# Sign products moved to GpSimd, key and query turning spread over the list steps, and two products of constants behind the lists

**Trace summary.** The page is one execution under the profiler, slowest core; times in us unless marked ns, Lnnn a source line. Parts: engine busy times, 40 slices in busy tenths (PEclk is TensorE's granted clock), DMA queues, the critical chain, the costliest instruction groups (busy, mean ns, idle before and its releaser), DMA issues.

```text
span 1185.3 us, 24807 instructions
## 1 busy us (share of the span) xinstructions
PE 1064.6 (90%) x9546; PEld 897.5 (76%) x9547; DVE 800.6 (68%) x1645; ACT 544.8 (46%) x929; POOL 445.1 (38%) x561
## 2 busy tenths in 40 slices
PE   4367998988989989989979999997999999999996
PEld 2246997977978878879968999995677777777774
DVE  6789999998889999999999999503422121221211
ACT  2376666576567676666676656621011111111110
POOL 0135455445345454454555445530411111111111
PEclk8598999988999999889999989997899999999998
DMA  6830000210011040000000000093132724421000
GB/s 139 260 79 2 1 9 1 49 34 22 14 28 28 2 95 1 15 1 9 9 15 1 14 2 2 8 344 117 46 128 79 266 78 152 159 78 35 34 35 4
DMA packets 81689, 70.94 MB, mean 60 GB/s; under 512 B 61935, under 2 KB 61935, under 8 KB 81586
## 3 DMA queue, kind: packets, MB, share of 16 engines
q1 hardware_dynamic: 77586, 58.26, 15.8%
q0 software_dynamic: 4000, 11.28, 2.8%
HBM read 60.08 MB, written 11.27 MB: 60 GB/s over the span
## 4 chain that ended last, share of the span: by engine, by line
PE 75%; DVE 6%; issue 5%; SPq 4%; ACT 4%; POOL 4%; DMA 0%; ACTq 0%; POOLq 0%; DVEq 0%
PE PM L1129 17%; PE SIX L1238 13%; PE PM L1245 10%; PE PM L1126 10%; PE SIX L1081 6%; PE SIX L1052 5%; PE SIX L1067 5%; DVE TOP L865 2%; PE SIX L1245 2%; DVE BIG L874 2%; PE PM L1144 1%; POOL P L530 1%; SPq L435 1%; SPq L447 1%; POOL XM L557 1%
## 5 line engine op out<-in xcount | busy, mean ns | idle before, releaser
L865 DVE MAX8 TOP<-BIG 128x8 f32<-128x576 f32 x576 | 405.7, 744 | 43.0 <-ACT BIG L680 42.9
L874 DVE MATCH_REPLACE8 BIG<-TOP,BIG 128x576 f32<-128x576 f32 x432 | 316.6, 738 | 0.0
L530 POOL TENSOR_TENSOR P<-BIG,P 128x576 f32<-128x576 f32 x144 | 202.7, 1430 | 150.8 <-ACT P L669 150.4
L1129 PE MATMUL PM<-XM,WMIX 128*128 128x128 f32 (+3 forms) x1728 | 226.8, 288 | 15.1 <-POOL XM L557 7.5
L1129 PEld LDWEIGHTS PM<-XM,WMIX 128*128 128x128 f32 x1728 | 214.6, 197 | 19.3 <-issue 7.1
L1001 DVE TENSOR_SCALAR WMIX<-SIX 128x512 f32<-128x512 f32 x22 | 15.2, 692 | 236.8 <-PE SIX L1238 236.8
L1126 PE MATMUL PM<-KSQ,WMIX 128*128 128x128 f32 (+3 forms) x1152 | 146.6, 283 | 0.5 <-ACT X1T L750 0.3
L1126 PEld LDWEIGHTS PM<-KSQ,WMIX 128*128 128x128 f32 x1152 | 139.4, 193 | 2.2 <-ACT X1T L750 0.5
L1245 PE MATMUL PM<-BIG,WMIX 128*128 x288 | 126.6, 592 | 0.0
L1081 PE MATMUL SIX<-BIG 128*64 128x65 f32 x2880 | 108.0, 234 | 15.9 <-ACT BIG L686 15.9
L1081 PEld LDWEIGHTS SIX<-BIG 128*64 128x64 f32 x2880 | 97.6, 147 | 25.4 <-ACT BIG L686 17.4
(11 more groups left out here) (127 smaller groups left out, 1130.7 us busy)
## 6 DMA issues: line engine op xcount, KB each, us to landing
BIG<-in_moe_w SPq DMA_DIRECT2D x16, 2048.0 KB, 13.1
x_rows<-XROW SPq DMA_DIRECT2D x24, 192.0 KB, 2.1
BIG<-in_k SPq DMA_DIRECT2D x32, 128.0 KB, 2.4
BIG<-in_q SPq DMA_DIRECT2D x32, 128.0 KB, 2.5
BIG<-in_v SPq DMA_DIRECT2D x32, 128.0 KB, 2.4
WMIX<-in_moe_w_k SPq DMA_DIRECT2D x1, 2048.0 KB, 8.7
WMIX<-in_moe_w_v SPq DMA_DIRECT2D x1, 2048.0 KB, 15.5
WMIX<-in_moe_w_r SPq DMA_DIRECT2D x1, 1024.0 KB, 10.8
```

The source lines that it names most:

```text
L530: nc.gpsimd.tensor_tensor(P[n % 2][:, t, :], SC[n % 3][:, t, :], P[n % 2][:, t, :], ALU.subtract).then_inc(sub_done, 1)
L865: nc.vector.max(TOP[:, n % 2, t, 8 * r:8 * r + 8], src[:, t, :]).then_inc(top, 1)
L874: nc.vector.match_replace(WK[:, t, :], TOP[:, n % 2, t, 8 * r:8 * r + 8], src[:, t, :], NEG).then_inc(top, 1)
L1129: last = nc.tensor.matmul(o, (wk if kind == "k" else wr)[:, c, f * 128:(f + 1) * 128], XM[:, at % 2, "kr".index(kind), c, 0:n], start=(c = ...
```

**Old kernel.**

| | us |
|---|---|
| median of 3 runs (1180.6 to 1188.14) | 1181.09 |
| the profiled execution | 1187.12 |
| its span | 1185.3 |

**Reference program.**

```python
# 4 batches, 8 heads, 576 tokens, head size 64
scores = scale * np.matmul(q, k.transpose(0, 1, 3, 2))
kth = np.partition(scores, -32, axis=-1)[..., -32:-31]      # the 32nd largest of each row
scores = np.where(scores >= kth, scores, -1e9) - row_max
attn = exp(scores) / (sum(exp(scores)) + 1e-9)
x = (attn @ v)                                # -> (4, 576, 512)

# first dense layer, tokens mixed with the one before them
xk = mu_k * x + (1 - mu_k) * x_prev;  xr = mu_r * x + (1 - mu_r) * x_prev
k = np.maximum(xk @ w_k, 0);  x1 = sigmoid(xr @ w_r) * (k * k @ w_v)

# second layer: 8 experts, each token goes to one, picked by argmax of x1 @ w_gate
# or kept from the token before by x1 @ w_local
out[b, s] = p[e] * (np.maximum(x1[b, s] @ w1[e], 0) @ w2[e])
```

**Patch.** The product that makes the negative maxima and the scaled thresholds of a step (`signs`, 128x4 elements) goes from VectorE, where it stood behind the first MAX8 of the next step, to GpSimd, ahead of its subtraction. ROOM goes from 2.9 to 2.6 for both places. The key and query jobs of a pair may start at other slots: one pair for each slot in the first two batches (the second batch's from slot 4 on), and three slots apart later. TensorE gets products of constants that nothing reads (`idle`) in places whose jobs fall short, for slots in which the estimates of all jobs sum to at most 2.5. The products of constants behind the last routing products go from five to two.

```diff
-ROOM = {"A": 2.9, "B": 2.9}
+ROOM = {"A": 2.6, "B": 2.6}
+BUSY = {"A": 2.3, "B": 2.0}
+STARVED = 2.5
...
-        todo += [(kind, g, 0, max(0, (g // PAIRS - 1) * SPB)) for kind in "KQT"]
+        todo += [(kind, g, 0, max(g - 2 if g < PAIRS else g, (g // PAIRS - 1) * SPB)) for kind in "KQT"]
...
     def needed(g):
 
-        return g // PAIRS * SPB + g % PAIRS * (1 if ORDER[g // PAIRS][0] < FULL else 0) - 6 - (2 if g < PAIRS else 0)
+        return g if g < 2 * PAIRS else (g // PAIRS - 1) * SPB + 3 * (g % PAIRS) + 4
...
+            def signs(n):          # now in the GpSimd program
+
+                wait(pool, top, CHAIN * (n + 1))
+                wait(pool, exp_done, 2 * (n - 1))
+                nc.gpsimd.tensor_tensor(NB[:, n % 2, :, :], TOP[:, n % 2, :, 0:TOPK:TOPK - 1],
+                                        const("signs").unsqueeze(1).to_broadcast([128, 2, 2]), ALU.mult).then_inc(topk_done, 1)
...
                 if 0 < k <= NSTEPS:
+                    signs(k - 1)
                     subtract(k - 1)
...
                         nc.vector.max(TOP[:, n % 2, t, 8 * r:8 * r + 8], src[:, t, :]).then_inc(top, 1)
                         at += 1
-                        if r == 0 and t == 0 and n > 0:
-                            signs(n - 1)
...
+            def idle(k, place):
+
+                if sum(parts_of(JOBS[j])[part] for at in "AB" for j, part in FILL.get((k, at), [])) > STARVED:
+                    return
+                left = BUSY[place] - sum(parts_of(JOBS[j])[part] for j, part in FILL.get((k, place), []))
+                j, _ = max(f for (at, where), fs in FILL.items() for f in fs if (at, where) <= (k, place))
+                for n in range(max(0, round(left / 0.213))):
+                    if n == 0:
+                        wait(pe, job_out, j)
+                    nc.tensor.matmul(PM[(j + 1) % 2][:, 0:128], ident, C[:, 0:128], start=True, stop=True)
...
                 job_parts(k, "A")
+                if k < NSTEPS:
+                    idle(k, "A")
                 if 0 <= k - 2 < NSTEPS:
                     with_v(k - 2)
                 job_parts(k, "B")
+                if k + 1 < NSTEPS:
+                    idle(k, "B")
...
             last.then_inc(route_pe, 1)
-            fill(5)
+            fill(2)
```

More of the change, by code:

```diff
@@ L419, in hold @@
             eng.sem_inc(held, 1)
+        CHAIN = 2 * (2 * TOPK // 8 - 1)
         block = ctx.enter_context(nc.Block())
@@ L592, in products @@
                         gate(j)
+            pool.wait_ge(consts_in, 16)
             for k in range(NSLOTS):
                 if 0 < k <= NSTEPS:
+                    signs(k - 1)
                     subtract(k - 1)
@@ L844, in _ @@
         def _(dve):
[L845 to L852, removed]
             def top32(n):
@@ L890, in _ @@
                 else:
-                    if k == NSTEPS:
-                        signs(k - 1)
                     reciprocals(k)
```

**Outcome.** The kernel now needs 1.6% more time.

The changed kernel took 1200.98 us (median of 4 runs, 1199.86 to 1202.82) against 1180.84 us for the kernel before, measured beside it: a ratio of 1.0163, 95% interval 1.0135 to 1.0192. It is slower by about 20 us, where 22 us faster was forecast. The profiled execution has a span of 1201.0 us, against 1185.3 us. The two traces are only 15.7 us apart, since the traced execution of the kernel before took 1187.12 us, some 6 us above its median.

What follows compares the result with a forecast made beforehand. VectorE was taken to bound the kernel from the first list to about 756 us, TensorE behind the lists. 12 + 10 + 5 + 2 - 7 = 22 us faster gave 1159 us, range 1146 to 1174.

Steps and rivals of the forecast that it cites:

- TensorE's wait of 17.29 us for keys and queries, and VectorE's stall of 12.01 us behind it: Early, second batch: forbidding a pair's key and query jobs before slot 4 was to give back all 12 us.
- GpSimd has room for it, and the lists themselves do not wait for it: List steps: the reason given for moving the sign product off VectorE, a move counted at 4 to 5 us.
- some 10 of the other 20 us of waits: Waits after crowded places or a lowered TensorE clock: smaller, spread jobs and filling products give back about half, 10 us.
- taking the product from VectorE gives 4 to 5 us: List steps: the sign product delays the next MAX8 by 0.06 us, 72 times; moving it gains 4 to 5 us.
- three products of constants fewer give about 2 us: Routing stage: with two products instead of five, the gather's arrival ends the wait; some 2 us come back.
- 7 us of work move behind the lists: Behind the lists: less room per place leaves more dense-layer work where TensorE has no gap; 7 us given back.
- The way to the other side that the prediction named: Full slots: TensorE is the limit; filling products and smaller room push 25 to 30 us behind the lists; about 1188 us.

**Why the prediction was wrong.**

The main cause of the 20 us is the place of the sign product in GpSimd's program. In the changed kernel it stands at the head of a slot, behind everything of the slot before, the squares, halves and gates of the jobs of place B among it. These run only when ScalarE has taken the job out of TensorE's bank. So in a slot in which TensorE is late, the 0.20 us product waits for the late job and for its 1.04 us square, ScalarE's mask waits for the product, the scores of the next list come out behind the mask, and VectorE stands. ScalarE's masks waited 54.1 us for the product in 45 steps, in 34 of them right behind a square, half or gate. Moving that one instruction ahead of those products, still on GpSimd and with nothing else changed, brought the ratio to the kernel before from 1.0163 (1.0135 to 1.0192) to 0.9996 (0.9976 to 1.0017). Making it on VectorE instead gave 0.9978, on ScalarE 0.9997. The Trainium skill says in Perfetto Trace Analysis, section Tensor Engine Instruction (MATMUL, LD_WEIGHTS), that "ACT/DVE/GPSIMD are strict FIFO"; the trace of the changed kernel agrees: the product started at 503.94, when the squares that began at 502.94 were ending, although its list had been finished 14.2 us before.

Point by point:

- That TensorE's wait of 17.29 us for keys and queries, and VectorE's stall of 12.01 us behind it, would go: right for VectorE, which in the changed kernel has no wait between the start and 74 us. TensorE still waits for keys and queries, 7.00 us at most, but VectorE does not stand behind it.
- That "GpSimd has room for it, and the lists themselves do not wait for it", said of the sign product: this is the step that failed. GpSimd was busy 38% of the span, which is room; but what counts is what stands ahead of the product in its program, and what that waits for. The lists do not read the product, yet the scores of the next list stand behind the mask in ScalarE's program, and the mask reads the product. The trace of the kernel before had shown one link of that chain, ScalarE's masks waiting for the product (sum, times, longest):

```profile
ACT P L669 <- DVE NB L851: 25.5, 13, 3.6
```

- That some 10 of the other 20 us of waits would come back: wrong in the changed kernel. Leaving out the start, VectorE's waits for scores and denominators up to the end of the lists are 34.7 us, after 34.3, though 14.6 us of early ones went. With the product back on VectorE and all else as changed they are 4.3 us. The smaller, spread jobs and the filling products together do what was forecast, and more (which of them does was not tried); the product's place took it away.
- That taking the product from VectorE gives 4 to 5 us: mis-sized. The lists' time without waits fell from 710.1 to 697.5 us, 12.6 us or 0.175 us for each step, not 0.06; by the product alone it is 9.1 us with ROOM at 2.6 and 11.5 us with 2.9. A row in which the product ran undisturbed was taken for all; its 72 executions took 17.7 us in sum, 0.246 us on average, with the longest at 0.97. But even in its better place on GpSimd (0.9996), or on ScalarE (0.9997), the kernel as a whole was no faster than with the product left on VectorE (0.9978), so this gain did not reach the end.
- That three products of constants fewer give about 2 us: right in kind. From the finished table of tokens to the first turning of the rows it took 6.2 us before and 4.6 us after, and now the wait is for the gather.
- That 7 us of work move behind the lists: mis-sized. By the schedule's own job sizes it was 13.0 us (56.7 against 43.7). The stretch behind the lists grew from 56.4 to 85.4 us, with TensorE busy 18.8 us longer, an estimated 7 us of it because the granted clock stood at 1.2 GHz for 17.2 us, and with 10 us more of gaps. The forecast had some of the work, but neither the gaps nor the lower clock behind the lists. With ROOM back at 2.9 the stretch was 58.9 us, at a granted clock of 1.00, so ROOM accounts for 26.5 of the 29 us. But the lists then ended 9.9 us later, and the time fell by 1.3%, from a ratio of 1.0163 to 1.0036.
- The way to the other side that the prediction named, 25 to 30 us of jobs pushed behind the lists by the filling products and the smaller room, ending at 1188 us, happened in part: 13 us of jobs went there, and the stretch grew by 29 us. It is not the main cause: 18 to 22 us belong to the product at either ROOM, and ROOM 2.6 alone makes the kernel before 1% faster (0.9903, 0.9870 to 0.9935).

The causes do not simply add. In the company of the rest of the change the smaller room costs 1.0% with the product on VectorE and 1.3% with it on GpSimd, so putting ROOM back alone took back most of the loss too. What the product on GpSimd does to the kernel before, with nothing else changed, was not tried.

ROOM and the rest of the change (start slots, filling products, fewer products of constants) work against each other. Each alone helps the kernel before: the smaller room by 1.0%, the rest by 1.2%. Together, with the product on VectorE, they give 0.2%, not clear of zero. The lists then end at 722.7 us, against 731.0 with the smaller room alone, but the stretch behind them takes 80.2 us against 64.0, with TensorE busy 69.4 us against 58.5 and 10.8 us of gaps against 5.5. Its line of the windows view, all of the change but the product:

```profile
722.70:802.90 80.20, 69.41 (x642) 67.38 (x641) 0.71 (x4) 22.08 (x50) 24.69 (x40) 0.93 0.45 168
```

One of its gaps is a wait of 4.7 us for ScalarE to take a job of logits out; with the smaller room alone no wait there is longer than 1.8 us. The granted clock is 0.93 there against 1.00; TensorE was busy in 7.3 us at the lower level, so by an estimate 4 of the 10.9 us more are the clock. The rest is work. By the sizes that the schedule itself uses, 56.7 us of jobs stand behind the lists against 53.1, and these 3.6 us come from the start slots, for the filling products are no jobs and do not enter the schedule; with ROOM at 2.9 the start slots move nothing there, 43.7 us with them and without. What opens the gaps, start slots or filling products, was not tried; of the 139 filling products (two records each in the trace), 122 run before 120 us, so most of them lie far from it.

The sum, in ratios: the product on GpSimd in that place +1.85%, all else of the change -0.22%, which is not clear of zero.

**What to carry to other kernels.**

Before a small instruction goes to an engine that has time, look at what it will stand behind in that engine's program, and what those instructions wait for; then follow who waits for it, and what stands behind that reader in its own program. A low busy share says nothing of this. The price of a small instruction is its sum over the trace, not one clean row. When jobs are dealt out by room and by start slots, the two are measured together: here the smaller room and the rest of the change each gained 1% alone and almost nothing combined. And work that moves behind a stage is not priced by its size alone: here gaps and a lower granted clock came with it.

**What the runs showed of the hardware.**

VectorE's product of two small tiles is held up by GpSimd. Two places in the timeline of the kernel before:

```profile
221.28 1.04 POOL L566 TENSOR_TENSOR KSQ<-KSQ 128x512 f32<-128x512 f32 x1 [2.16 <-ACT KSQ L742]
221.68 0.66 DVE L851 TENSOR_TENSOR NB<-TOP,C 128x4 f32<-128x4 f32 x1
```

```profile
705.13 1.03 POOL L539 TENSOR_TENSOR XR<-OS,RD 128x512 f32<-128x512 f32 x1
705.24 0.94 DVE L851 TENSOR_TENSOR NB<-TOP,C 128x4 f32<-128x4 f32 x1
```

The 128x4 product, 0.14 us when nothing is in its way, lasts 0.66 and 0.94 us and ends within 0.03 us of the end of GpSimd's instruction. All 16 of the 72 products that lasted over 0.2 us end that way, 0.02 us behind an instruction of GpSimd that had begun before them, while the 576 MAX8 all take 0.73 to 0.76 us. In sum the 72 products took 17.7 us instead of 10.4. The Trainium skill states this in SBUF — State Buffer, section SBUF: two separate sides, as an exclusive lock on a pair of ports that VectorE needs for an instruction with two SBUF inputs; this trace agrees, with those numbers. By an estimate from them this is what the product cost the lists: 72 times 0.06 us is 4.3 us, the stretching adds 7.3, and the 11.6 us stand beside 9.1 and 11.5 measured where the product alone moved, and 12.6 with the whole change.
